# A projection folded into the second matrix, added up by matmuls with a selector, and a reordered start

### What does this kernel compute?

```python
# 1. windowed attention with memory: batch 4, heads 8, seq 768, head_dim 64
for c in range(nc):                       # chunks of 32, context 16 left and 8 right, 8 memory keys
    scores = scale * (q_c @ k_full.T); a = softmax(scores); out[c] = a @ v_full
x = out.reshape(3072, 512)
# 2. rational feed-forward, d_ff 2048
h = x @ w_in
g = (a0 + a1*h + a2*h**2 + a3*h**3) / (1 + |b0|*|h| + |b1|*h**2 + 1e-6)
x = g @ w_out
# 3. soft mixture of experts: 8 experts, 4 slots each, hidden 1024
logits = x @ phi                          # 3072 x 32
d = softmax over the tokens (logits); slot_input = d.T @ x
slot_out[e] = relu(slot_input[e] @ w1[e]) @ w2[e]
out = softmax over the slots (logits) @ slot_out
```

### Which lines change?

Wp is computed another way: a product now covers one quarter f of w_out, with its four kd parts side by side in the four row groups of a bank instead of summed; VectorE copies each bank to SBUF; and 16 matmuls against the 0/1 selector `srep` add the four parts and turn the result at once. The last copy to Wp is then a plain one. The early loads of w1 come one step later, as the copies use their place. Besides, the turn of d is an ordinary matmul with the identity instead of a transpose; the rounding of the first quarter of w_in moves from VectorE to ScalarE, ahead of the copy of pT; and VectorE's first subtraction moves behind `o_norm` of the first tile.

```diff
@@ names and loads
-        woT = wout[...].rearrange("p (k f n) -> p k f n", f=FC, k=KD)
-        wp_rows = Lall[:, 0:16, :].rearrange("p a b -> p (a b)")
+        woT = wout[...].rearrange("p (f k n) -> p k f n", f=FC, k=KD)
+        wp_parts = early[:, :].rearrange("p (f n) -> p f n", f=FC)
+        wp_bank = [sl, mb]
...
-                if t == 2:
+                if t == 3:
+                    sp.wait_ge(wps_psum, 1)
                     load_quarter(0, 0)
                     load_quarter(0, 1)
-                if t == 4:
-                    sp.wait_ge(wp_psum, 1)
@@ TensorE
-                transpose(l_bank(n)[:, 2 * P + NS:2 * P + 2 * NS], dT[0:NS, :]).then_inc(dk_psum, 1)
+                mm(l_bank(n)[:, 2 * P + NS:2 * P + 2 * NS], dT[0:NS, :], ident[0:NS, 0:NS],
+                   start=True, stop=True).then_inc(dk_psum, 1)
...
-            def wp_product(kd):
-                pe.wait_ge(woT_ready[kd], 16)
-                for f in range(FC):
-                    i = mm(sl[NS * f:NS * f + NS, :], phi_s[:, kd, :], woT[:, kd, f, :], start=kd == 0, stop=kd == KD - 1)
-                if kd == KD - 1:
-                    i.then_inc(wp_psum, 1)
-
-            def wp_turns():
-                pe.wait_ge(wp_row, 1)
+            def wp_product(f):
+                pe.wait_ge(woT_ready[f], 16)
+                need(pe, wp_part, f - 1)
+                for kd in range(KD):
+                    i = mm(wp_bank[f % 2][NS * kd:NS * kd + NS, :], phi_s[:, kd, :], woT[:, f, kd, :], start=True, stop=True)
+                i.then_inc(wp_psum, 1)
+
+            def wp_sums(f):
+                pe.wait_ge(wp_part, max(f + 1, 3))
                 for j in range(4):
-                    i = transpose(mb[:, j * P:j * P + P], wp_rows[:, j * P:j * P + P])
-                i.then_inc(wpT_psum, 1)
+                    i = mm(sl[:, P * f + NS * j:P * f + NS * j + NS], wp_parts[:, f, j * P:j * P + P], srep[:, 0:NS],
+                           start=True, stop=True)
+                if f == FC - 1:
+                    i.then_inc(wps_psum, 1)
@@ TensorE, step 1 (products 0 and 1 stay at the end of step 0, 2 and 3 where they were in step 1)
                     d_transpose(*prev2)
...
+                if second:
+                    wp_sums(0)
+                    wp_sums(1)
                 if here:
                     hidden(*here, 3, range(0, KD // 2))
...
                 if second:
-                    wp_turns()
+                    wp_sums(2)
+                    wp_sums(3)
@@ ScalarE
-            def wp_row_copy():
-                act.wait_ge(wp_psum, 1)
-                A(wp_rows, sl[:, :], ACT.Copy).then_inc(wp_row, 1)
-
             def wp_copy():
-                act.wait_ge(wpT_psum, 1)
-                A(Wp[:, :, :].rearrange("p (f j) s -> p f j s", f=FC), mb[:, :].rearrange("p (j f s) -> p f j s", j=4, f=FC),
-                  ACT.Copy).then_inc(wp_sb, 1)
+                act.wait_ge(wps_psum, 1)
+                A(Wp[:, :, :].rearrange("p a b -> p (a b)"), sl[:, :], ACT.Copy).then_inc(wp_sb, 1)
...
             softmax_exp(0, 0)
+            w_high(0)
             pT_copy(0, 0)
             x_high(0, 0)
             w_high(1)
@@ VectorE
+            def wp_copy(f):
+                dve.wait_ge(wp_psum, f + 1)
+                V.tensor_copy(wp_parts[:, f, :], wp_bank[f % 2][:, :]).then_inc(wp_part, 1)
...
                 if prev:
                     activation(*prev, 3)
+                if second:
+                    wp_copy(0)
+                    wp_copy(1)
                 if nxt:
                     softmax_max(*nxt)
                 if here:
                     cubic(*here, 0)
...
+                if second:
+                    wp_copy(2)
                 if here:
                     activation(*here, 0)
...
                 if nxt:
                     o_norm(*nxt)
+                if second:
+                    wp_copy(3)
...
+            softmax_max(0, 0)
             dve.wait_ge(const_ready, 16)
             V.tensor_scalar(bm[:, :], bc[:, :], -1.0, None, ALU.mult).then_inc(consts_done, 1)
+            o_norm(0, 0)
             dve.wait_ge(consts_done, 5)
             V.tensor_tensor(bm[:, :], bm[:, :], bc[:, :], ALU.max).then_inc(consts_done, 1)
-            softmax_max(0, 0)
-            w_high(0)
             w_low(0)
-            o_norm(0, 0)
             x_low(0, 0)
```

More of the change, by code:

```diff
@@ L91, in build @@
         aT = gT[:, 0:4, :]
-        woT = wout[:, :, :].rearrange("p a b -> p (a b)").rearrange("p (k f n) -> p k f n", f=FC, k=KD)
-        wp_rows = Lall[:, 0:16, :].rearrange("p a b -> p (a b)")
+        woT = wout[:, :, :].rearrange("p a b -> p (a b)").rearrange("p (f k n) -> p f k n", f=FC, k=KD)
+        wp_parts = early[:, :].rearrange("p (f n) -> p f n", f=FC)
         so = g[:, 1, 0:512]
@@ L153, in build @@
         win_ready = [sem(f"win_ready{i}") for i in range(FC)]
-        woT_ready = [sem(f"woT_ready{i}") for i in range(KD)]
+        woT_ready = [sem(f"woT_ready{i}") for i in range(FC)]
         wout_ready = sem("wout_ready")
         consts_done = sem("consts_done")
-        w_hi_first = sem("w_hi_first")
         w_hi_done = sem("w_hi_done")
@@ L160, in build @@
         wp_psum = sem("wp_psum")
-        wp_row = sem("wp_row")
-        wpT_psum = sem("wpT_psum")
+        wp_part = sem("wp_part")
+        wps_psum = sem("wps_psum")
         wp_sb = sem("wp_sb")
@@ L271, in load_w_in, with load_woT @@
                 sp.dma_start(w_raw[f], w_in[f]).then_inc(win_ready[f], 16)
-            def load_woT(kd):
-                sp.dma_start(woT[:, kd, :, :], w_outT[kd]).then_inc(woT_ready[kd], 16)
+            def load_woT(f):
+                sp.dma_start(woT[:, f, :, :], w_outT[f]).then_inc(woT_ready[f], 16)
             load_qk(0, 0)
@@ L283, in _ @@
             load_w_in(3)
-            for kd in range(KD):
-                load_woT(kd)
+            for f in range(FC):
+                load_woT(f)
             for t in range(2, T):
@@ L778, in step @@
                     hidden_reads(*here, 2)
-                if known and n == 1:
-                    wp_row_copy()
                 if prev and not drain:
@@ L979, in step @@
                     accumulate(*prev2)
-            def w_high(f):
-                dve.wait_ge(win_ready[f], 16)
-                V.tensor_copy(w_hi[:, f, :, :], w_raw[f]).then_inc(w_hi_first, 1)
             def w_low(f):
[L987 to L990, removed]
+                dve.wait_ge(w_hi_done, f + 1)
                 V.tensor_tensor(w_lo[:, f, :, :], w_raw[f], w_hi[:, f, :, :].bitcast(f32), ALU.subtract).then_inc(w_lo_done, 1)
@@ L1115 @@
     give("w_out", w_out.reshape(F // P, P, DM).transpose(1, 0, 2))
-    give("w_out_t", w_out.reshape(F // 512, 512, DM // P, P).transpose(2, 3, 0, 1))
+    give("w_out_t", w_out.reshape(F // 512, 512, DM // P, P).transpose(0, 3, 2, 1))
     rows = _np.arange(P)
```

### What does the profiler show before the change?

How to read it: one execution, slowest core, us unless ns; L and a number is a source line. 1 busy time by engine, 2 the same in 40 slices (tenths; PEclk the granted TensorE clock), 3 DMA queues, 4 the chain that set the end, 5 groups by cost and what they waited for, 6 DMA issues and landing times.

```text
span 544.1 us, 15702 instructions
## 1 busy us (share of the span) xinstructions
PE 511.5 (94%) x6508; PEld 373.2 (69%) x6508; DVE 444.9 (82%) x824; ACT 408.6 (75%) x775; POOL 0.2 (0%) x4
## 2 busy tenths in 40 slices
PE   2899999999999999999999999999999999679993
PEld 1657777877777777778777777777777777424552
DVE  5797898999899899999988999999899998451243
ACT  1777989888888888898888889888988898511122
POOL 0000000000000000000000000000000000000000
PEclk9999999999999999999999999999999999779997
DMA  8982462113302220321022112202220249989998
GB/s 345 428 328 96 160 252 98 38 64 99 98 19 83 99 92 8 100 98 74 27 100 98 35 66 99 100 5 96 99 91 10 80 156 339 412 331 367 408 412 360
DMA packets 23398, 85.29 MB, mean 157 GB/s; under 512 B 2592, under 2 KB 2720, under 8 KB 21408
## 3 DMA queue, kind: packets, MB, share of 16 engines
q1 hardware_dynamic: 23184, 84.09, 40.8%
q10 hardware_dynamic: 144, 0.20, 0.1%
HBM read 77.99 MB, written 6.29 MB: 155 GB/s over the span
## 4 chain that ended last, share of the span: by engine, by line
PE 89%; DVE 5%; ACT 2%; issue 1%; DMA 1%; DVEq 0%; SPq 0%; ACTq 0%
PE hb L405 17%; PE hb L407 16%; PE hb L406 16%; PE gb L344 9%; PE sl L452 4%; PE at L344 4%; PE mb L429 4%; PE at L382 3%; PE at L358 3%; PE hb L613 1%; PE at L575 1%; PE hb L575 1%; PE sl L561 1%; PE mb L344 1%; PE mb L437 1%
## 5 line engine op out<-in xcount | busy, mean ns | idle before, releaser
L405 PE MATMUL hb<-w_hi,x_hi 128*128 128x512 f32 x384 | 163.0, 424 | 1.5 <-DVE x_lo L886 1.5
L407 PE MATMUL hb<-w_hi,x_lo 128*128 128x512 f32 x384 | 152.1, 396 | 0.0
L406 PE MATMUL hb<-w_lo,x_hi 128*128 128x512 f32 x384 | 151.6, 395 | 0.0
L405 PEld LDWEIGHTS hb<-w_hi,x_hi 128*128 128x128 f32 x384 | 72.7, 189 | 33.0 <-issue 20.3
L407 PEld LDWEIGHTS hb<-w_hi,x_lo 128*128 128x128 f32 x384 | 72.4, 189 | 17.0
L895 DVE SCALAR_TENSOR_TENSOR qq<-h,bm,ab 128x512 f32<-128x512 f32 x96 | 71.8, 748 | 12.5 <-ACT h L694 12.5
L406 PEld LDWEIGHTS hb<-w_lo,x_hi 128*128 128x128 f32 x384 | 73.0, 190 | 12.1
L692 ACT ACTIVATE hs<-hb 128x512 f32<-128x512 f32 x96 | 56.5, 589 | 28.3 <-PE hb L407 28.2
L699 ACT ACTIVATE qq<-qq,cq 128x512 f32<-128x512 f32 x96 | 69.9, 728 | 10.4 <-DVE qq L895 10.3
L900 DVE SCALAR_TENSOR_TENSOR tt<-tt,cst,hs 128x512 f32<-128x512 f32 x96 | 72.1, 751 | 3.4
L910 DVE SCALAR_TENSOR_TENSOR g<-tt,cst,qq 128x512 f32<-128x512 f32 x96 | 71.5, 746 | 2.1
(11 more groups left out here) (152 smaller groups left out, 534.5 us busy)
## 6 DMA issues: line engine op xcount, KB each, us to landing
place<-w SPq DMA_DIRECT2D x60, 512.0 KB, 8.3
v_in<-v_windows SPq DMA_DIRECT2D x24, 520.0 KB, 5.5
kw<-k_windows SPq DMA_DIRECT2D x24, 512.0 KB, 4.6
qT<-q_t SPq DMA_DIRECT2D x24, 256.0 KB, 3.0
wout<-w_out_t SPq DMA_DIRECT2D x4, 1024.0 KB, 21.0
wout<-w_out SPq DMA_DIRECT2D x4, 1024.0 KB, 8.5
g<-w_in SPq DMA_DIRECT2D x3, 1024.0 KB, 9.2
out_dram<-o_c SPq DMA_DIRECT2D x6, 512.0 KB, 5.1
```

Source lines behind the costliest of these rows:

```text
L405: mm(o, x_hi[:, p, xs], w_hi[:, f, kd, :], start=kd == 0, stop=False)
L406: mm(o, x_hi[:, p, xs], w_lo[:, f, kd, :], start=False, stop=False)
L407: i = mm(o, x_lo[:, p, xs], w_hi[:, f, kd, :], start=False, stop=kd == KD - 1)
```

### How long did it take before?

| | before |
|---|---|
| time of the profiled execution | 545.95 us |
| span of its trace | 544.1 us |
| PE busy | 511.5 us, 94% |
| DVE busy | 444.9 us, 82% |
| ACT busy | 408.6 us, 75% |
| PE in the chain that ended last | 89% of the span |
| stretch 36 to 56 us (step 1, in part): PE, DVE, ACT busy | 20.00, 16.73, 15.97 us |
| stretch 96 to 116 us (steady loop): PE, DVE, ACT busy | 20.00, 18.62, 17.45 us |

### Faster or slower?

Slower: a run takes 1.4% more time than it did.

The changed kernel takes 555.61 us (median of 4 executions, 553.39 to 555.97), beside 547.32 us for the kernel before (4 executions, 545.92 to 549.54): 1.0138 times the time before, with a 95% interval of 1.0114 to 1.0162. By this ratio it is slower by some 7.5 us; the two medians of four differ by 8.3 us. The forecast was 551.0 us, with 553.0 as the upper end of its range.

The account below looks back on a forecast made before the run. The prediction took TensorE's stream, with almost no idle time in the tile loop, as the bound. Start 1.1, first copy 0.8, sums 2.7 and turn of d 0.5 made 5.1 us more: 551.0 us, range 547.8 to 553.0.

Parts of the forecast that it names:

- sizing the turn of d: All tiles: two passes instead of one, 0.31 against 0.24 us at most, 0 to 1.7 us over 24 tiles, taken as 0.5.
- The sums for Wp: Second tile, TensorE: 16 full matmuls for four transposes, about 0.2 us each, 3.2 us less 0.5 for the turns: 2.7 us.
- The wait for the first copy: Second tile: the third product of w_out must wait for VectorE's first copy, about 0.8 us.
- The start: Before the first hidden product: pT leaves 0.7 us later, and x_lo, with that product, is late by 1.1 us.
- The other side: Turn of d: an ordinary matmul fits among matmuls more cheaply than a transpose, 0.25 us saved per tile, time 545.0 us.

### Why was the prediction wrong?

**The main cause.** The forecast said slower, by 5.1 us; it was some 7.5 us, mainly because the turn of d, now two passes instead of one, makes a step of the steady loop 0.16 us longer, 18.78 us instead of 18.62. The forecast had allowed 0.5 us for all 24 tiles, 0.02 us for each. Twenty steady steps are 3.2 us longer in the traces, and from the first turn of d to the last it is 2.9 us (409.92 against 407.01), as the last steps don't all lose it. With the transpose put back alone the changed kernel took 551.85 us instead of 555.61, 3.8 us less (3.5 by the ratios to the kernel before). With the ordinary matmul put alone into the kernel before, that took 550.44 us instead of 547.75, 2.7 us more, and its step grew from 18.62 to 18.79 us. The rest of the loss is mostly the new way to Wp, 3.3 us when made alone (551.01 against 547.75 us), and the new order at the start, 0.82 us in the traces.

The two traces differ by 7.3 us in all. They lose 0.8 us up to the first hidden product, 3.1 us from there to the first turn of d, 2.9 us from the first turn to the last and 0.7 us behind it; the first input, which landed 0.2 us earlier, gives that back.

**The step that failed: sizing the turn of d.** The prediction compared busy times, 0.31 us of another pair of passes against 0.24 us for the transpose, and called the difference of 0.07 us the most that a turn could lose; then it took less than a third of that, 0.5 us over the 24 tiles. But a busy time in this profile runs on under the next instruction, and says nothing about when that can start. From start to start the transpose held TensorE for 0.18 us, which the prediction had read too, and the two passes hold it for 0.33. The rows of before had no pair in that place to read it from. The nearest one, at 82.43 us in the kernel before, has the next group 0.14 us behind it; together with the four transposes of that group it held the stream for 0.53 us, where four transposes ahead of a hidden product took 0.35 to 0.38 alone. That makes 0.15 to 0.18 us for a pair there, about half of what it costs in the place of d.

When the same ordinary matmul was issued as a single fp32r pass it held TensorE for 0.21 us, the step fell to 18.65 us and the time to 550.85 us. So most of the cost, 0.12 of 0.15 us, is the second pass; the change from transpose to ordinary matmul is worth 0.03 us. The sums for Wp show a like price for a pass: 16 passes with 128 columns of weights and only 32 moving columns hold the stream for 1.71 us, 107 ns each.

The Trainium skill, page "TensorE: Matmul & The Clock Gate", section "LDWEIGHTS (loading the stationary operand)", states that a weight load takes its number of columns divided by 1.2 in ns, whatever the number of rows, and that 32x128 costs the same as 128x128. Worked out from it, an estimate, 128 columns take 107 ns. The spacing in this trace agrees: 107 ns between passes with 128 rows, and about 0.12 us for a second pass with 32 rows. The busy time of a load does not: it is 0.19 us with 128 rows and 0.18 us with 32, and runs on under the next one. The Trainium skill, page "FP8 and Floating Point Precision", section "TensorE Precision Notes", states that true fp32 takes four passes through the array; the traces here show two instructions per fp32 matmul and one for fp32r, and can't show what happens inside one.

**The base.** 1.4 us of the distance between 551.0 and 555.61 us is not a term of the sum: the prediction stood on 545.95 us, and the kernel before had a median of 547.32 us beside the changed one and 547.75 us later on. The differences are what the terms of the sum are to be held against: 5.1 us forecast, 7.5 us measured by the ratio.

**The sums for Wp: right in kind, a little small.** The prediction had 16 full matmuls at about 0.2 us less 0.5 for the turns, 2.7 us. They take 1.71 and 1.70 us, less 0.38: 3.0 us. Each is two passes of 107 ns.

**The wait for the first copy: right.** 0.8 us was forecast, and TensorE waits 0.82 us for it. The other three copies fit into VectorE's gaps: no other wait of TensorE for them shows in the trace.

**The start: right in kind, too large.** 1.1 us was forecast, 0.82 us came, counted from the first attention matmul. ScalarE copied pT at 10.91 us and not at 11.3. Of this 0.22 us is the earlier input; the rest is that the rounding and the copy begin before the end of what is ahead of them, as the starts 8.57, 9.11 and 10.91 with durations of 0.63 and 1.90 us for the first two show. Durations added end to end were too much, here and on VectorE, where x_lo begins at 16.12 and the subtraction ahead of it ends at 16.21.

**Left out of the sum: a wait that fell away.** The first `logits` used to wait 0.76 us for Wp. The same copy to Wp, in the same place of ScalarE's order, now ends in time, as the attention matmuls ahead of `logits` start later: at 61.73 us instead of 57.21, while the copy moved only from 58.20 to 61.37. The reason is in the order: ScalarE comes to the copy 4.12 us after it begins to read the quarter of `hidden` before it, in both kernels (54.08 to 58.20 and 57.25 to 61.37), and the second group of sums, 1.70 us in the place of 0.38 for the turns, stands behind the products of that quarter. It delays the attention matmuls and not the copy.

**The other side.** That an ordinary matmul would be cheaper than a transpose among matmuls, 0.25 us saved per tile, had the wrong sign: even as a single pass it is 0.03 us dearer. And 0.25 us was more than the 0.18 us that the transpose held TensorE from its start to the next.

**What stays open.** After the last turn of d the changed kernel takes 69.1 us and the one before 68.4; over the six traced kernels this stretch varies from 68.4 to 70.7 us. The granted clock falls in it at differing times: 0.83 of full speed between 456 and 476 us in the trace of before, 1.00 there and 0.74 in the 20 us behind it in the one after. Whether the change moves that stretch, by some 0.7 us, was not settled. Nor was it shown why a pair of passes holds TensorE for 0.33 us in the place of d, for 0.21 us among the sums and for less ahead of the transposes.

### What carries over to other kernels?

Where TensorE's stream is full, price a small matmul by the time from its start to the start of the next instruction, in the same neighbourhood, and by its count of instructions in the trace: an fp32 matmul against the identity is two passes here where a transpose is one, and a pass with 128 weight columns held the stream for some 0.11 us although only 32 columns moved. Then multiply by the tiles: 0.16 us in a loop of 24 tiles cost as much as a whole new stage of 16 matmuls that runs once, about 3 us each. A copy that VectorE makes in its free time still costs TensorE a wait, 0.82 us here, if the next product needs its bank at once.

### What did the runs show of the hardware?

A pass with 128 weight columns held TensorE for 107 ns with 32 moving columns; the pair with 128 moving columns, from 67.24 to 67.46 us in the changed kernel, took 0.22 us, no more:

```profile
67.24 0.39 PE L436 MATMUL mb<-part,cst 128*128 128x128 f32 x2
67.46 0.31 PE L437 MATMUL mb<-cst,part 128*128 128x32 f32 x2
67.60 0.64 PE L343 MATMUL at<-cst,sc 128*128 128x128 f32 x4
67.99 0.48 PE L404 MATMUL hb<-w_hi,x_hi 128*128 128x512 f32 x1
```

A pass thus took 0.11 us with 32 moving columns, in the sums, as with 128, though the busy times, 0.39 and 0.31 us for a pair, suggest a difference. A single distance between starts can mislead as well: the second pair has the next group only 0.14 us behind it, and the pair with the four transposes that follow takes 0.53 us, six passes at 0.09 us. The landing of the first input varied from 5.66 to 6.22 us between the traced kernels with the same loads ahead of it, which is as large as some of the terms that were to be measured; counting from the first matmul takes it out.
